# Attention scores from split operands: three products of 256 columns in place of two fp32 products of 128

## What was changed

For the 80 units that run beside the blocks, ScalarE copies the keys of both heads at once into the rounded type (`k_split`, upper part), and each head's receptances into its half of a tile whose other half stays zero (`r_split`); the plain fp32 copy of the receptances stays. VectorE then forms the lower parts by three subtractions (`turned_lower`). TensorE forms the scores of both heads as three products of 256 columns: keys as weights, the two zero-padded receptances side by side. The 16 units ahead of the blocks keep the fp32 products. The zeros are written once at the start.

```diff
--- before.py
+++ after.py
@@ -103,10 +103,13 @@
         hid = sb("hid", [P, 2, TB])
         y_stage = sb("y_stage", [P, KC, TB])
         raw = sb("raw", [P, RING, 3 * DM])
-        dec = sb("dec", [P, 2 * 2 * H * HP + RING * 2 * P])
+        dec = sb("dec", [P, 2 * 2 * H * HP + 2 * 2 * P])
         r_dec = dec[:, 0:2 * H * HP].rearrange("p (a h d) -> p a h d", a=2, h=H)
         k_dec = dec[:, 2 * H * HP:4 * H * HP].rearrange("p (a h d) -> p a h d", a=2, h=H)
-        kT = dec[:, 4 * H * HP:].rearrange("p (a e t) -> p a e t", a=RING, e=2)
+        kT = dec[:, 4 * H * HP:].rearrange("p (a e t) -> p a e t", a=2, e=2)
+        split = sb("split", [P, 6 * P], f32r)
+        k_split = split[:, 0:2 * P].rearrange("p (h t) -> p h t", h=2)
+        r_split = split[:, 2 * P:6 * P].rearrange("p (h e t) -> p h e t", h=2, e=2)
         r_fac = sb("r_fac", [P, DM])
         k_fac = sb("k_fac", [P, DM])
         u_all = sb("u_all", [P, DM])
@@ -171,6 +174,7 @@
         fac_r = sem("fac_r")
         fac_k = sem("fac_k")
         r0_done = sem("r0_done")
+        zeroed = sem("zeroed")
         whi_first = sem("whi_first")
         gate_done = sem("gate_done")
         value_done = sem("value_done")
@@ -220,6 +224,7 @@
         bonus_done = sem("bonus_done")
         turned = sem("turned")
         turned_read = sem("turned_read")
+        turned_lo = sem("turned_lo")
         scores_done = sem("scores_done")
         masked = sem("masked")
         unit_done = sem("unit_done")
@@ -847,10 +852,19 @@
                 act.wait_ge(turned, a + 1)
                 if a >= RING:
                     act.wait_ge(unit_done, a - RING + 1)
+                if a > LEAD:
+                    act.wait_ge(scores_done, a)
+                elif a >= 2:
+                    act.wait_ge(scores_done, a - 1)
                 src = unit_bank(a)
+                if a >= LEAD:
+                    act.copy(k_split[:, 0, :], src[:, 0:P])
                 for e in range(2):
                     rows = slice(e * HP, (e + 1) * HP)
-                    act.copy(kT[rows, a % RING, e, :], src[rows, 0:P])
+                    if a < LEAD:
+                        act.copy(kT[rows, a % 2, e, :], src[rows, 0:P])
+                    else:
+                        act.copy(r_split[rows, 0, e, :], src[rows, P:2 * P])
                 act.copy(rT[:, a % RING, :], src[:, P:2 * P]).then_inc(turned_read, 1)
 
             def carry_state(a):
@@ -1097,8 +1111,12 @@
         @block.vector
         def _(dve):
             dve.memset(w_col[:, :], 1.0).then_inc(w_ones, 1)
-            dve.memset(zero[:, :], 0.0)
+            dve.memset(zero[:, :], 0.0).then_inc(zeroed, 1)
             dve.memset(one[:, :], 1.0)
+            dve.wait_ge(zeroed, 1)
+            for e in range(2):
+                rows = slice((1 - e) * HP, (2 - e) * HP)
+                dve.tensor_copy(r_split[rows, :, e, :], zero[rows, 0:1].unsqueeze(2).broadcast_to([HP, 2, P]))
             dve.wait_ge(w_in[0], 16)
             dve.wait_ge(w_in[1], 16)
             dve.tensor_scalar(w_col[:, :], w_col[:, :], DECAY_MIN, DECAY_MAX, ALU.max, ALU.min).then_inc(w_clamped, 1)
@@ -1136,6 +1154,17 @@
                     dve.wait_ge(unit_done, a - 1)
                 dve.tensor_tensor(scoreT[:, a % 2, :, :], unit_bank(a)[:, 2 * P:4 * P].rearrange("p (e t) -> p e t", e=2),
                                   mask.unsqueeze(1).broadcast_to([P, 2, P]), ALU.mult).then_inc(masked, 1)
+
+            def turned_lower(a):
+
+                dve.wait_ge(turned_read, a + 1)
+                src = unit_bank(a)
+                dve.tensor_tensor(k_split[:, 1, :], src[:, 0:P], k_split[:, 0, :].bitcast(f32), ALU.subtract)
+                for e in range(2):
+                    rows = slice(e * HP, (e + 1) * HP)
+                    last = dve.tensor_tensor(r_split[rows, 1, e, :], src[rows, P:2 * P], r_split[rows, 0, e, :].bitcast(f32),
+                                             ALU.subtract)
+                last.then_inc(turned_lo, 1)
 
             def update_state(a):
                 pair = a % PAIRS
@@ -1218,6 +1247,8 @@
                     normalise(ended_before(at, 1))
                 if input_at(at) is not None:
                     input_lo(input_at(at))
+                if turns_at(at) is not None:
+                    turned_lower(turns_at(at))
 
             def input_part_lo(b, n):
                 if b >= NSB:
@@ -1455,9 +1486,17 @@
                 pe.transpose(unit_bank(a)[:, P:2 * P], both(r_dec, c % 2, pair), ident).then_inc(turned, 1)
 
             def scores(a):
+                if a >= LEAD:
+                    pe.wait_ge(turned_lo, a - LEAD + 1)
+                    place = unit_bank(a)[:, 2 * P:4 * P]
+                    r_hi, r_lo = (r_split[:, e, :, :].rearrange("p e t -> p (e t)") for e in range(2))
+                    pe.matmul(place, k_split[:, 0, :], r_hi, start=True, stop=False, skip_group_check=True)
+                    pe.matmul(place, k_split[:, 0, :], r_lo, start=False, stop=False, skip_group_check=True)
+                    pe.matmul(place, k_split[:, 1, :], r_hi, start=False, stop=True, skip_group_check=True).then_inc(scores_done, 1)
+                    return
                 pe.wait_ge(turned_read, a + 1)
                 for e in range(2):
-                    last = pe.matmul(unit_bank(a)[:, (2 + e) * P:(3 + e) * P], kT[:, a % RING, e, :], rT[:, a % RING, :],
+                    last = pe.matmul(unit_bank(a)[:, (2 + e) * P:(3 + e) * P], kT[:, a % 2, e, :], rT[:, a % RING, :],
                                      start=True, stop=True, skip_group_check=True)
                 last.then_inc(scores_done, 1)
 
```

## What the kernel has to compute

```python
# r, k, v: (4, 8, 768, 48); w, u: (8, 48)
for t in range(S):
    cur = einsum('bhd,bhe->bhde', u[None] * k[:, :, t], v[:, :, t])
    y[:, :, t] = einsum('bhd,bhde->bhe', r[:, :, t], state + cur)
    state = w[None, :, :, None] * state + einsum('bhd,bhe->bhde', k[:, :, t], v[:, :, t])
x = y.transpose(0, 2, 1, 3).reshape(3072, 384)
x = rms_norm(x) * rms_g
x = (silu(x @ w_gate) * (x @ w_val)) @ w_out           # d_ff 1536
out = (sigmoid(x @ w2_gate) * (x @ w2_val)) @ w2_out
```

## Baseline

| what | value |
|---|---|
| median of 3 runs | 1023.29 us |
| the profiled execution, its own time | 1025.8 us |
| its span in the profile | 1023.9 us |
| TensorE products busy | 1009.0 us, 99% |
| TensorE weight loads busy | 961.6 us, 94% |
| VectorE busy | 605.8 us, 59% |
| ScalarE busy | 489.2 us, 48% |
| GpSimd busy | 483.6 us, 47% |
| granted clock of TensorE | 0.997 |

### Its profile

How to read it: one execution, slowest core, us unless ns; L and a number is a source line. 1 busy time by engine, 2 the same in 40 slices (tenths; PEclk the granted TensorE clock), 3 DMA queues, 4 the chain that set the end, 5 groups by cost and what they waited for, 6 DMA issues and landing times.

```text
span 1023.9 us, 17673 instructions
## 1 busy us (share of the span) xinstructions
PE 1009.0 (99%) x5952; PEld 961.6 (94%) x5952; DVE 605.8 (59%) x1194; ACT 489.2 (48%) x1215; POOL 483.6 (47%) x597
## 2 busy tenths in 40 slices
PE   8899999999999999999999999999999999999997
PEld 8899999999999988888888889999999999999997
DVE  6765555454455445444534637668766866686664
ACT  6544434433444333343433427557555755575552
POOL 5735555455477555554312812626352635262222
PEclk9999999999999999999999999999999999999999
DMA  8425232323233222313114267755755575556531
GB/s 188 111 71 139 68 104 66 90 81 99 79 100 108 83 88 80 96 62 96 47 47 147 85 250 256 266 155 155 238 167 162 157 236 167 158 155 207 161 93 49
DMA packets 129888, 132.28 MB, mean 129 GB/s; under 512 B 80129, under 2 KB 100482, under 8 KB 129282
## 3 DMA queue, kind: packets, MB, share of 16 engines
q1 hardware_dynamic: 128546, 130.90, 43.1%
q10 hardware_dynamic: 1248, 0.20, 0.1%
HBM read 101.19 MB, written 29.88 MB: 128 GB/s over the span
## 4 chain that ended last, share of the span: by engine, by line
PE 92%; POOL 4%; issue 2%; DVE 1%; DMA 1%; ACT 0%; SPq 0%; POOLq 0%; DVEq 0%; ACTq 0%
PE ps_v L1504 14%; PE acc L1540 14%; PE ps_g L1504 14%; PE acc L1610 4%; PE acc L1611 4%; PE acc L1612 4%; PE ps_t L1460 3%; PE ps_y L1482 3%; PE ps_x L1588 2%; PE ps_y L1588 2%; PE ps_y L1589 2%; PE ps_y L1590 2%; PE ps_x L1589 2%; PE ps_x L1590 2%; PE ps_y L1487 2%
## 5 line engine op out<-in xcount | busy, mean ns | idle before, releaser
L733 POOL TENSOR_TENSOR xh<-stage,xh 128x384 fp32r<-128x384 f32 x96 | 98.5, 1047 | 198.8 <-ACT xh L959 197.6
L1504 PE MATMUL ps_g<-xh,arena 128*128 128x384 f32 (+1 forms) x756 | 169.2, 368 | 0.4 <-POOL arena L649 0.4
L1540 PE MATMUL acc<-xh,arena 128*128 128x384 f32 (+1 forms) x756 | 168.9, 366 | 0.0
L1504 PE MATMUL ps_v<-xh,arena 128*128 128x384 f32 (+1 forms) x756 | 168.8, 367 | 0.0
L1504 PEld LDWEIGHTS ps_g<-xh,arena 128*128 128x128 f32 x756 | 133.3, 189 | 12.0 <-POOL arena L649 0.5
L1504 PEld LDWEIGHTS ps_v<-xh,arena 128*128 128x128 f32 x756 | 133.0, 189 | 11.4
L1540 PEld LDWEIGHTS acc<-xh,arena 128*128 128x128 f32 x756 | 132.6, 188 | 11.3 <-DVE xh L1202 0.2
L853 ACT COPY dec<-ps_t 64x128 f32<-64x128 f32 x172 | 44.7, 260 | 148.6 <-PE ps_t L1455 147.4
L895 ACT CAST xh<-hid 128x384 fp32r<-128x384 f32 (+1 forms) x84 | 46.9, 559 | 117.1 <-DVE hid L1197 114.9
L1610 PE MATMUL acc<-arena,xh 128*128 128x384 f32 x276 | 92.3, 334 | 1.7 <-POOL xh L733 1.7
L1612 PE MATMUL acc<-arena,xh 128*128 128x384 f32 x276 | 92.2, 334 | 0.0
(11 more groups left out here) (255 smaller groups left out, 2421.6 us busy)
## 6 DMA issues: line engine op xcount, KB each, us to landing
arena<-w_parts SPq DMA_DIRECT2D x160, 384.0 KB, 3.6
w_parts<-xh SPq DMA_DIRECT2D x24, 512.0 KB, 2.6
raw<-in_r SPq DMA_DIRECT2D x24, 192.0 KB, 2.9
raw<-in_v SPq DMA_DIRECT2D x24, 192.0 KB, 3.7
w_down<-xh SPq DMA_DIRECT2D x12, 384.0 KB, 2.6
dec<-y SPq DMA_DIRECT2D x4, 1152.0 KB, 7.8
arena<-w_down SPq DMA_DIRECT2D x4, 1152.0 KB, 9.9
out<-raw SPq DMA_DIRECT2D x24, 192.0 KB, 3.8
```

What stands on the lines that cost most here:

```text
L733: pool.tensor_tensor(h_part(p, u, 1), sig[:, u, :], h_part(p, u, 0).bitcast(f32), ALU.subtract).then_inc(hlo2_done, 1)
L1504: last = pe.matmul(out_ap, lhs, rhs, start=(done == 0), stop=(done == total - 1))
L1540: last = pe.matmul(acc[m][:, 0:tokens(n)], x, z, start=(f == 0 and e == 0), stop=(f == NF - 1 and e == 2), skip_group_check=True)
```

## A guess before measuring

TensorE was taken to set the time beside the first layer's blocks, any stall adding to the end: 1023.3 - 10 (products) + 32 + 13 (stalls) + 3 (queued units) = 1061 us. Predicted 1060, 8 times in 10 between 1040 and 1076.

## On the chip

Change in run time: +2.5%.

The changed kernel took 1048.79 us (median of 4 runs, 1048.07 to 1051.48) against 1024.35 before in the same comparison: ratio 1.0251, 95% interval 1.023 to 1.0272, slower. The forecast was 1060 with a range from 1040 to 1076. The profiled span grew from 1023.9 to 1046.3 us, by 22.4 us, at the same granted clock (0.997 and 0.999); the execution profiled before the change took 1025.8 us, 1.5 above its median.

The account below looks back on a forecast made before the run.

Parts of the forecast that it names:

- The chain would be 2.04 us: Between turn and scores: four ScalarE copies 1.07 us, three VectorE subtractions 0.87 and two hand-overs about 0.1, 2.04 us together.
- would stall 0.8 us a unit: Scores in 384-token blocks: TensorE leaves 1.22 us for the chain, so 40 units stall 0.8 us each, adding 32 us.
- 3 us more for units queued behind a chunk's input split: On VectorE: a few units' subtractions queue behind a chunk's own input split, adding perhaps 3 us.
- In 512-token blocks the stall would be 0.4 us: Scores in 512-token blocks: TensorE leaves 1.65 us for the chain, so 32 units stall 0.4 us each, adding 13 us.
- The products would save 0.12 us a unit: Score products on TensorE: three of 256 columns take 0.33 to 0.50 us against 0.50; 80 units give back 10 us.
- Eight units in the first block: First block: two groups of products lie between turn and scores, so these eight units don't stall.
- The way to the other side: Copies and subtractions overlap until the chain fits TensorE's gap; only the saving is left, 1014 us; faster was given 0.06.
- load on VectorE: Experiments' rival: added work on VectorE and ScalarE delays the blocks' own operations; above 1038 us with subtractions moved; no chance given.
- Dearer products: Experiments' rival: the new zero-padded products are the loss; below 1040 us with two fp32 products; no chance given.

## Review

### Why the prediction was right

The main cause of the outcome is TensorE's wait for a longer chain between a unit's turn and its scores. With VectorE's three subtractions kept but moved behind the unit's mask, so that the scores no longer wait for them (and leave out the terms of the lower parts, at the same number of products), the kernel took 1020.78 us in place of 1048.79, and the three 384-token blocks after the first 230.69 us in place of 255.64: 24.95 us for 40 units. The changed kernel's trace shows the wait itself: in those blocks the scores' weight loads waited 29.1 us for VectorE's last subtraction, 0.62 us in a typical unit, and most of that reached the end.

Point by point, with what the forecast said first:

- The chain would be 2.04 us, from four copies of 0.27, three subtractions of about 0.29 and two hand-overs of together 0.1. It measured 1.85. The pieces were right (0.27, and 0.28 to 0.29), but they overlap: the second copy started 0.16 us after the first, and the second subtraction 0.21 us after the first. Adding whole durations counted 0.17 us twice, and the hand-overs were 0.08 us.
- In 384-token blocks TensorE leaves 1.22 us and would stall 0.8 us a unit, 32 us in all, with 3 us more for units queued behind a chunk's input split. It cost 25 us where 35 was forecast. The gap was right, and the chain's overlap is the difference in a typical unit: its weight load waited 0.62 us. Four units that queued waited 1.7 to 1.85 us, 4.7 us more together than typical ones, so the 3 us for them was a fair guess; only two of the four stood behind the input split, the other two behind a chunk's mean square and normalisation.
- In 512-token blocks the stall would be 0.4 us, 13 us for 32 units. It cost 2.8 us (196.77 us in the changed kernel against 193.99 with the subtractions behind the mask, two blocks). This is the term most off. The chain was again 0.19 us shorter, so the weight load came only 0.24 us late, and in these blocks the scores' weight load used to start 0.22 us before its product. That lead took up most of the rest, and 0.09 us a unit was left: the forecast measured the gap to the weight load and not to the product.
- The products would save 0.12 us a unit, 10 us. They saved 1.92 us over 40 units and 2.89 over 32 (232.61 to 230.69 and 196.88 to 193.99 us, with the subtractions behind the mask), 0.05 to 0.09 us a unit, some 5 us; why the 384-token blocks kept less is open. In that kernel the scores hold the weight-load stream for 0.41 us against 0.50 before. A step from one score product to the next takes 0.11 us for 128 columns in fp32 and 0.12 for 256 in the rounded type, and the change goes from four such steps to three, as each fp32 product shows as two records. The Trainium skill (TensorE: Matmul & The Clock Gate, LDWEIGHTS (loading the stationary operand)) gives a weight load as its columns divided by 1.2 in nanoseconds, by which an estimate for 128 is 107; the trace's steps of 0.11 to 0.12 us agree. Whether the load or the 256 columns set the step is not shown: the blocks' products of 384 columns come at about 0.17 us, which scales to 0.11 for 256.
- Eight units in the first block, with two groups between turn and scores, were said not to stall. Five didn't. Three waited 2.1 us together at the weight load, yet the first block's end came 0.9 us earlier than before (108.47 in place of 109.35 us): the kernel before has there one wait for a mask of 2.0 us, with a granted clock of 0.98 from 40 to 109 us; in the changed kernel two such waits take 1.0 us together, at a clock of 1.00.
- The way to the other side, a chain that fits the gap and a saving alone (1014 us), is what the kernel without subtractions measures: 1019.16 us. It needed the subtractions out of the chain; overlap alone gave only 0.19 us.

The sum with measured terms is -5 + 25 + 3 = +23 us, with the first block +22, beside the 22.4 us by which the span grew. The forecast of +37 had the path and the sign of each term right. Its stall terms were 20 us too large, and its saving was twice the measured one, which by chance took back 5 us of that error.

Of the rivals, load on VectorE is refuted by the run with the subtractions moved: 149.39 us of VectorE's work in the 384-token blocks against 154.76, and no loss. Dearer products are refuted by the run with two fp32 products behind the same chain: 1054.08 us, not less than 1048.79, and by the run with the subtractions moved, which keeps the three products of 256 columns and loses nothing. And the length of the chain is shown by taking one copy of 0.27 us out of it: the wait in a typical unit fell from 0.62 to 0.34 us and the kernel took 1039.38 us. Whether the true lower parts can be formed early enough to keep the saving was not tried; that five units with two groups between turn and scores did not wait suggests a turn one stage earlier.

### What to carry to other kernels

Where one engine is busy without a break and its operands come from others, price a change by two numbers read from one timeline: how long the chain from the last product to the next will be, and how long the busy engine works on something else meanwhile. Here a saving of 0.05 to 0.09 us a unit in the products was paid for with 0.62 us on average where the chain was 0.63 us longer than the other work, and with 0.09 us where it was 0.2 us longer. For the chain, add the spacings of neighbouring operations and not their durations, and measure the gap to the point at which the busy engine truly stops.

### What the runs showed of the hardware that was not expected

- VectorE's subtraction of 64x128 takes 0.28 us (median 285 ns) with one operand in PSUM. In the run in which the subtractions read the fp32 copy in SBUF, and so both operands from there, the median was as low (289 ns), but single ones took up to 1.378 us while GpSimd ran operations on SBUF operands: of the 71 that overlapped with a GpSimd operation 39 took over 0.4 us, of the 89 others none over 0.29. The line for all 160 of them (duration min/median/max):

```profile
L1165 DVE TENSOR_TENSOR split<-rT,split x160: 273/289/1378, 41.9 to 543.4; 64x128 fp32r<-64x128 f32 x160
```

  The Trainium skill (SBUF — State Buffer, SBUF: two separate sides) says that a VectorE operation with two SBUF inputs and a GpSimd operation that reads SBUF exclude each other for whole instructions. The 2.38 us for a pair beside GpSimd's run of operations agrees.

- In that same kernel TensorE, idle for 2.2 us while it waited for the mask, came back at a lower granted clock (the windows view; the last columns are clock, DMA share and GB/s):

```profile
142.00:144.40 2.40, 0.30 (x2) 0.00 (x0) 2.35 (x5) 0.00 (x0) 2.40 (x4) 1.00 0.51 203
144.40:148.00 3.60, 3.53 (x14) 3.53 (x15) 2.03 (x6) 0.51 (x1) 2.39 (x7) 0.54 0.04 15
```

  0.54 is close to the lower of the two levels, 1.2 of 2.4 GHz, for most of 3.6 us. By these rows an estimate of the price is another 1.7 us (3.6 times 0.46) on top of the wait. The changed kernel's 40 stalls in the 384-token blocks, at most 1.5 us for the products, drew no such fall: the clock was 1.00 there.
